# Two score levels of the first units in other PSUM banks, first loads on two queues, set-up spread over engines, orders set anew

**Profiler page.** How to read it: one execution, slowest core, us unless ns; L and a number is a source line. 1 busy time by engine, 2 the same in 40 slices (tenths; PEclk the granted TensorE clock), 3 DMA queues, 4 the chain that set the end, 5 groups by cost and what they waited for, 6 DMA issues and landing times.

```text
span 800.9 us, 25806 instructions
## 1 busy us (share of the span) xinstructions
PE 750.8 (94%) x10624; PEld 637.6 (80%) x10624; DVE 496.6 (62%) x1079; ACT 441.4 (55%) x966; POOL 151.5 (19%) x241
## 2 busy tenths in 40 slices
PE   2478999999989999999999999999999999999997
PEld 2357878888878888888888888788888888888886
DVE  8596886974657846646756655756655862543333
ACT  5586784864654755554754564654663763333222
POOL 3333230331312311220321220321220210000000
PEclk9998999999999999999999999999999999999999
DMA  7424566548336452373353273454273243253652
GB/s 230 139 68 126 176 230 235 183 175 300 130 105 225 129 194 89 99 263 138 100 183 130 81 250 119 145 173 145 70 260 121 76 151 124 82 194 128 219 187 98
DMA packets 34021, 125.54 MB, mean 157 GB/s; under 512 B 5104, under 2 KB 10608, under 8 KB 33904
## 3 DMA queue, kind: packets, MB, share of 16 engines
q1 hardware_dynamic: 33712, 123.79, 45.5%
q10 hardware_dynamic: 192, 0.10, 0.0%
HBM read 105.39 MB, written 17.30 MB: 153 GB/s over the span
## 4 chain that ended last, share of the span: by engine, by line
PE 87%; DVE 4%; issue 3%; DMA 2%; ACT 2%; SPq 1%; POOL 0%; DVEq 0%; ACTq 0%; POOLq 0%
PE acc L664 25%; PE hid L649 24%; PE flex L601 12%; PE flex L632 12%; PE flex L531 4%; PE flex L615 3%; PE flex L571 2%; PE flex L546 2%; PE flex L558 2%; DMA x_t<-x_t 1%; PE flex L582 1%; PE flex L510 1%; PE flex L535 1%; ACT att L1031 1%; DVE r_t L808 1%
## 5 line engine op out<-in xcount | busy, mean ns | idle before, releaser
L664 PE MATMUL acc<-g_hi,w 128*128 128x512 f32 (+1 forms) x624 | 201.1, 382 | 1.6 <-DVE g_lo L897 1.1
L649 PE MATMUL hid<-y_hi,w 128*128 128x512 f32 (+1 forms) x624 | 201.1, 380 | 0.5 <-ACT act L1031 0.3
L893 DVE TENSOR_TENSOR act<-act 128x512 f32<-128x512 f32 (+1 forms) x104 | 68.3, 657 | 143.8 <-ACT g_hi L1031 143.7
L1258 POOL TENSOR_TENSOR k_t<-k_t,w_up 128x256 f32<-128x256 f32 x120 | 82.7, 706 | 284.5 <-PE flex L531 248.7
L664 PEld LDWEIGHTS acc<-g_hi,w 128*128 128x128 f32 x624 | 114.9, 188 | 24.2 <-issue 1.7
L649 PEld LDWEIGHTS hid<-y_hi,w 128*128 128x128 f32 x624 | 115.8, 189 | 22.8 <-issue 1.1
L1031 ACT ACTIVATE r_right<-r_t 64x256 f32<-64x256 f32 x240 | 100.1, 417 | 35.7 <-DVE r_t L808 32.7
L1031 ACT ACTIVATE act<-hid 128x512 f32<-128x512 f32 (+1 forms) x104 | 58.6, 564 | 108.5 <-PE hid L649 107.8
L649 PE MATMUL hid<-y_lo,w 128*128 128x512 f32 (+1 forms) x312 | 117.0, 375 | 0.0
L664 PE MATMUL acc<-g_lo,w 128*128 128x512 f32 (+1 forms) x312 | 116.9, 375 | 0.0
L632 PE MATMUL flex<-ln_hi,out_hi 128*128 128x256 f32 x288 | 81.1, 282 | 0.5 <-DVE ln_lo L877 0.5
(11 more groups left out here) (107 smaller groups left out, 1190.1 us busy)
## 6 DMA issues: line engine op xcount, KB each, us to landing
w<-split_w SPq DMA_DIRECT2D x88, 768.0 KB, 4.5
split_w<-w SPq DMA_DIRECT2D x16, 768.0 KB, 5.2
k_t<-in_kT SPq DMA_DIRECT2D x11, 512.0 KB, 5.3
w_t<-in_wT SPq DMA_DIRECT2D x11, 512.0 KB, 6.2
r_t<-in_rT SPq DMA_DIRECT2D x11, 512.0 KB, 5.6
v_n<-in_vN SPq DMA_DIRECT2D x12, 384.0 KB, 4.1
out<-o_stage SPq DMA_DIRECT2D x5, 768.0 KB
o_stage<-in_w2in SPq DMA_DIRECT2D x16, 192.0 KB, 2.7
```

The source lines that it names most:

```text
L649: last = mm(hid[:, cols], w2[:, step % RING, w, k * P:(k + 1) * P], y[:, k, cols], start=n == 0, stop=n == len(terms) - 1)
L664: last = mm(acc[:, d, cols], w2[:, step % RING, w, rows], gx[:, step % 2, cols], start=j == 0 and n == 0, stop=j == final and n == 2, skip ...
L893: e.tensor_tensor(act[:, step % 2, cols], act[:, step % 2, cols], act[:, step % 2, cols], ALU.mult).then_inc(g_ready, 1)
L1258: e.tensor_tensor(halves(k_t[K_BUF[l + 1]][:, half(h)], l)[:, :, 0, :], left, right_w, ALU.mult).then_inc(k_ready[h], 1)
```

**Timings so far.**

| | us |
|---|---|
| median of 3 runs | 802.0 (796.19, 802.0, 804.18) |
| the profiled execution's own time | 802.63 |
| its span, first to last instruction | 800.9 |
| PE busy (10,624 matmuls, and as many weight loads beside them) | 750.8, 94% |
| DVE busy | 496.6, 62% |
| ACT busy | 441.4, 55% |
| POOL busy | 151.5, 19% |
| chain that ended last, share of PE | 87% |

**Computes.**

```python
for t in range(S):                                   # S = 768, D = 48
    cur = einsum('bhd,bhe->bhde', u[None] * kt, vt)
    y[:, :, t] = einsum('bhd,bhde->bhe', rt, state + cur)
    state = wt[:, :, :, None] * state + einsum('bhd,bhe->bhde', kt, vt)
# first MLP, d_ff = 1024
h = x @ w_in; sm = softmax(h); solu = h * sm
ln = (solu - mean) / sqrt(var + 1e-6) * g_ln
x = ln @ w_out
# second MLP, d_ff = 2048
out = maximum(x @ w_in2, 0) ** 2 @ w_out2
```

**Patch.** It has six parts.

1. `score_bank`: in units 0 and 1 the scores of levels 2 and 3 go to `hid` (half 0) and `acc` 2 (half 1) instead of `flex`. So in these units level 2 no longer waits for DVE to have taken levels 0 and 1, and level 4 waits for level 1's scores instead of level 3's. The first `up` and the first `down` get a wait for the last of these scores.
2. First loads: `w` of both halves and `rO` of half 0 are issued by ACT, the others by SP.
3. Set-up: one part of `r_right` is cleared by POOL. `eps` is made by ACT. The masks become work with a place of its own: POOL makes them after its first `carry_k`, DVE reduces them just ahead of the first scores.
4. Pieces 2, 3 and 4 are each loaded only when level 1, 2 or 3 of half 0 is through PE. v of unit 0 comes behind them.
5. Unit 0's `carry` of level 5 is left out: it only served `read_state`, which unit 0 doesn't have. `r_count` makes up for it. In unit 2, SP's wait before the load of r changes accordingly.
6. All five tables of orders have other numbers.

The diff, with one row each of two tables and without what only repeats:

```diff
-    {"load_w": 2, "load_odd": 6, "load_k": 1, "repack": 7, "load_r": 5, "load_v": 9, "load": {5: 0, 6: 3, 7: 4, 8: 8}},
+    {"load_w": 2, "load_odd": 5, "load_k": 3, "repack": 6, "load_r": 0, "load_v": 7, "load": {5: 1, 6: 4, 7: 8, 8: 9}},
 ...
-    {"level": ((1, 2), (6, 4), (7, 9), (8, 11), (10, 13), (12, 14)), "bonus": (0, 3), "k_natural": 15, "output": 16, "state": 17, "read_state": 5},
+    {"level": ((3, 0), (4, 6), (5, 9), (8, 11), (10, 13), (12, 14)), "bonus": (2, 7), "k_natural": 15, "output": 16, "state": 17, "read_state": 1},
 ...
-INITIAL = 8
+INITIAL = 6
 ...
+def r_count(u, l):
+
+    return level_count(u, l) - (1 if u else 0)
 
 ...
+        def score_bank(u, l, h):
+
+            if u < G and l // 2 == 1:
+                return acc[:, KD - 1] if h else hid[:, :]
+            return flex[:, h]
 ...
                 sp.dma_start(r_t[0][:, half(h)], rT[0][:, half(h)]).then_inc(r_in[0] if h else r_first, 16)
                 if h == 0:
                     sp.dma_start(u_rows[:, :], uT).then_inc(u_loaded, 16)
-                sp.dma_start(w_t[:, half(h)], wT[0][:, half(h)]).then_inc(w_in if h else w_first, 16)
-                for i in range(2):
-                    cols = slice(h * HC // 2, (h + 1) * HC // 2)
-                    sp.dma_start(r_right[half_rows(i), i, 0, cols], rO[0, half_rows(i), cols]).then_inc(ro_in if h else ro_first, 16)
+            for i in range(2):
+                cols = slice(HC // 2, HC)
+                sp.dma_start(r_right[half_rows(i), i, 0, cols], rO[0, half_rows(i), cols]).then_inc(ro_in, 16)
             sp.dma_start(gain[:, :], gcol).then_inc(gain_loaded, 16)
             for n in range(STAGES):
+                if n > 1:
+                    sp.wait_ge(level_mm[0], n)
                 load_piece(n)
-                if n == 1:
-                    load_v(0)
+            load_v(0)
 ...
                     if l % 2:
                         pe.wait_ge(side_ready[h], level_count(u, l // 2, 3))
-                    else:
+                    elif u >= G:
                         pe.wait_ge(level_taken[h], scores_taken(u, l - 1))
+                    elif l == 4:
+                        pe.wait_ge(level_taken[h], scores_taken(u, 1))
+                    elif u:
+                        pe.wait_ge(level_taken[h], scores_taken(u - 1, l + 1))
 ...
-                            last = mm(flex[block_rows(q % 2 * 2 + n), h, c:c + BK], left[:, o:o + BK],
+                            last = mm(score_bank(u, l, h)[block_rows(q % 2 * 2 + n), c:c + BK], left[:, o:o + BK],
 ...
+                if step == 0:
+                    pe.wait_ge(level_taken[0], scores_taken(G - 1, 3))
 ...
+                if step == 0:
+                    pe.wait_ge(level_taken[1], scores_taken(G - 1, 3))
 ...
                 v.wait_ge(level_mm[h], level_count(u, l | 1))
+                if u == 0 and l == 0:
+                    v.wait_ge(masks_ready, 1)
 ...
+            def masks(u):
+
+                v.wait_ge(init_p, 3)
+                for l in range(IN_BK):
+                    pairs, off = P >> (l + 1), P - (2 * P >> (l + 1))
+                    e.reduce_max(mask[:, off // NBK:(off + pairs) // NBK],
+                                 steps_mask[:, off:off + pairs].rearrange("p (n a) -> p a n", n=NBK), AX.X)
+                e.reduce_max(diag_mask[:, :], ident[:, :].rearrange("p (n a) -> p a n", n=NBK), AX.X).then_inc(masks_ready, 1)
 ...
-                        if i == at["carry"][l][h]:
+                        if i == at["carry"][l][h] and (u or l < IN_BK):
 ...
+            e.memset(r_right[half_rows(1), 0, :, :].rearrange("p s n -> p (s n)"), 0.0).then_inc(init_v, 1)
             for i in range(2):
-                e.memset(r_right[half_rows(1 - i), i, :, :].rearrange("p s n -> p (s n)"), 0.0).then_inc(init_v, 1)
                 e.memset(heads[half_rows(i), i:i + 1], 1.0).then_inc(init_v, 1)
                 e.memset(heads[half_rows(1 - i), i:i + 1], 0.0).then_inc(init_v, 1)
             e.memset(att[:, :, :, :].rearrange("p x i t -> p (x i t)"), 0.0).then_inc(init_v, 1)
-            e.memset(eps[:, :], -0.5).then_inc(init_v, 1)
-
-            v.wait_ge(init_p, 2)
-            for l in range(IN_BK):
-                pairs, off = P >> (l + 1), P - (2 * P >> (l + 1))
-                e.reduce_max(mask[:, off // NBK:(off + pairs) // NBK],
-                             steps_mask[:, off:off + pairs].rearrange("p (n a) -> p a n", n=NBK), AX.X)
-            e.reduce_max(diag_mask[:, :], ident[:, :].rearrange("p (n a) -> p a n", n=NBK), AX.X).then_inc(masks_ready, 1)
-            v.wait_ge(masks_ready, 1)
+
             v.wait_ge(init_v, INITIAL)
             v.wait_ge(u_loaded, 16)
             for turn in range(3):
 ...
+            for h in range(2):
+                s.dma_start(w_t[:, half(h)], wT[0][:, half(h)]).then_inc(w_in if h else w_first, 16)
+                for i in range(0 if h else 2):
+                    cols = slice(0, HC // 2)
+                    s.dma_start(r_right[half_rows(i), i, 0, cols], rO[0, half_rows(i), cols]).then_inc(ro_first, 16)
+            s.wait_ge(masked, 2)
+            a(eps[:, :], steps_mask[:, 0:1], ACT.Copy, scale=-0.5).then_inc(eps_ready, 1)
             s.wait_ge(init_v, INITIAL)
 ...
+            def masks(u):
+
+                pool.wait_ge(eps_ready, 1)
+                for l in range(IN_BK):
+                    pairs = P >> (l + 1)
+                    cols = steps_mask[:, P - 2 * pairs:P - pairs]
+                    e.affine_select(out=cols, in_=cols, compare_op=ALU.is_ge, fill=0.0, base=0,
+                                    pattern=[[-(2 << l), pairs]], channel_multiplier=1).then_inc(masked, 1)
+                    pool.wait_ge(masked, l + 3)
+                    last = e.affine_select(out=cols, in_=cols, compare_op=ALU.is_ge, fill=0.0, base=(1 << l) - 1,
+                                           pattern=[[2 << l, pairs]], channel_multiplier=-1)
+                last.then_inc(init_p, 1)
 ...
+            e.memset(r_right[half_rows(0), 1, :, :].rearrange("p s n -> p (s n)"), 0.0).then_inc(init_p, 1)
```

More of the change, by code:

```diff
@@ L102 @@
[L102 to L104 removed]
+    {"bonus": (0, 3), "carry": ((1, 5), (4, 7), (6, 10), (11, 15), (16, 18), (23, 33)), "w_products": 2, "scores": ((9, 13), (12, 19), (14, 21), (17,
+     22), (20, 24)), "output": 30, "state": 32, "x_low": 34, "piece": {0: 25, 1: 26, 2: 27, 3: 28, 4: 29, 5: 31}, "masks": 8},
```

171 lines of the change are left out of this document (83 added, 88 removed).

**Estimate beforehand.** PE's matmul count bounds 240 to 790 us; gains lie in earlier idle time. Start 5.3 + unit 1 2.7 + later 1.0 = 9.0 us off 802.63 (793.6) or the median (793.0); forecast 793.5 us, range 786 to 802.

**Outcome.** New time over old: 0.994, so faster.

| | before | after |
|---|---|---|
| median of 20 executions each, us | 801.1 (795.64 to 805.18) | 796.3 (790.65 to 802.23) |
| ratio | | 0.994, 95% 0.9916 to 0.9964 |
| profiled execution, its span | 802.63, 800.9 | 795.18, 793.5 |

The change makes the kernel 0.6% faster, 4.8 us on the medians: inside the forecast's range of 786 to 802, with the sign that it had, and about half of the 9.0 us of its sum. The range also holds the 801.1 us of the kernel before, so a time inside it says little by itself. One of the 20 executions after took 1054.39 us at a mean granted clock of 0.66 and is left out of the range above and of the ratio. The two profiled executions differ by 7.4 us of span.

What follows compares the result with a forecast made beforehand.

Steps and rivals of the forecast that it cites:

- Where the time is won: Whole kernel: gains lie before 240 us, where PE has idle time; from 240 to 790 us matmul count binds.
- Start, part one: Unit 0's set-up: DVE's first product at about 5.1 us, ACT's first copy of r at 7.1 instead of 9.80.
- the load of r is late next, 4.7 to 5.5 us: Unit 0's set-up: r's landing sets DVE's first product, taken as 5.1 instead of 6.59 us, so 1.5 us won.
- Start, part two: Unit 0's levels: banks remove PE's waits, ACT ends on `att` at 25.0 instead of 30.3; 5.3 us won, bounds 1.8 to 7.4.
- Costs of the start: Unit 0: clearing, `eps` and pacing cost nothing; POOL's masks could slow DVE's products, kept inside the 1.8 us bound.
- Unit 1: Unit 1: 2.7 us won from waits, transposes and clock, less DVE's added work; bounds 6 and -2.
- unit 1 wins nothing: Rival: the banks work, but DVE bounds unit 1 and the clock falls as before; 796 or 797 us, chance 0.26.
- 1.0 + 1.9 - 1.7 + 1.5: Unit 1: DVE's idle time, `solu` transposes moved into a wait, DVE's added work less some hiding, half the clock loss.
- Later: After unit 1, two PE waits for instructions cost 8.5 us; 1.0 us won, bounds 8.5 won and 8.5 lost.
- Both mechanisms: Later units: under new orders PE's waits for instruction packets can vanish or double, each also costing clock.
- where the rival had them: Rival "slower": new orders bring more instruction waits, in units 2 and 3, at 4.3 us each; 812 us, chance 0.10.
- other transfers delay the packets: Later units: PE runs out of instructions where a packet is due within short matmuls and other DMA transfers delay it.

Runs made afterwards that it cites:

- the second profile of before: The kernel before, unchanged, profiled a second time; 801.75 us.
- the run on one queue: The kernel after with all first loads back on SP's queue in the order of before, everything else new; ratio 0.996 to the kernel before.
- the shifted ones: The kernels before and after, each with 128 more do-nothing instructions ahead of PE's first matmul; ratios 1.0282 and 1.0272 to the kernel before.
- the shifted kernel before: The kernel before with 128 more instructions (waits already met) on PE's queue ahead of its first matmul; ratio 1.0282.

**Why the prediction was right, and by how much not.**

- **Where the time is won.** Right: before 240 us. The start wins 4.1 us at h0 in the two first profiles (5.4 against the second profile of before). Part of it is the wait for "issue" of the earlier trace rows, which the kernel after did not have in its profile and three of the runs with new orders had again, at 0.6 to 1.0 us. The forecast had 5.3, with 34.8 for the first matmul of the MLP; it came at 35.95.
- **Start, part one.** The step "the load of r is late next, 4.7 to 5.5 us" failed: I took landing times of one queue for two. The product started at 6.89 because `u_rows` came late, ACT's first copy of r at 8.30 instead of 7.1. The run on one queue had its product at 4.67 and its copy at 6.98, near those figures, but w's second half and the first pieces came 1.1 to 1.2 us later there, and the start was no shorter.
- **Start, part two.** ACT ended on `att` at 27.1 where I took 25.0. From its first copy of r it took 18.8 us, with 16.4 busy; I had 15.8 busy and 17.9 in all. By subtraction 1.2 of the 2.1 us missed are the later beginning, but the run on one queue began at 6.98 and ended on `att` at 27.7, so the beginning alone is not the cause. The one cost that is shown is the pacing, which I had put at nothing: ACT waits 0.95 us for piece 2, and with its work behind `att` ACT ends there 1.0 us sooner. The rest stays open. That the banks take away the waits was right, and they carry the gain: without them none of it is left.
- **Costs of the start.** The cost feared from POOL's masks did not come to DVE: the pair of products took 0.92 us beside them, against 1.53 beside POOL's carry, and 0.88 on one queue, where the masks ran later. POOL paid instead. Masks that overlap a two-input product of DVE took 0.43, 0.39 and 0.64 us, and the same three in the run on one queue, beside none, 0.20, 0.20 and 0.19; it cost nothing, since POOL's next carry waited for PE behind them. The last of the three, after and on one queue:

```profile
8.54 0.64 POOL L1318 TENSOR_SCALAR_AFFINE_SELECT steps_mask<-steps_mask 128x8 f32<-128x8 f32 x1
```

```profile
9.20 0.19 POOL L1314 TENSOR_SCALAR_AFFINE_SELECT steps_mask<-steps_mask 128x8 f32<-128x8 f32 x1
```

- **Unit 1.** This is the term that failed: 2.7 us forecast, 0.1 measured from h0 to h1 (42.30 against 42.42) and 0.6 from h0 to h2. The rival "unit 1 wins nothing", 796 to 797, is what the time says, though with a start smaller than it had and a later part larger. The failed step is the sum of four single terms along PE (1.0 + 1.9 - 1.7 + 1.5). The level passes did move by up to 7.4 us, but softmax and layer norm on DVE and ACT end the unit (2.4 us less work on DVE ahead of them moved h1 by 1.05 us; levels 4.2 us sooner did not), and the low clock stayed for 10.24 us as before. I had written that DVE is the bound there and still counted PE's waits as won. The new order is not without effect, though: under the new start and the new later orders the old one takes 2.0 us more to h1, and unit 2 gives that back.
- **Later.** 1.0 won was forecast. The span from h2 on is 2.6 us shorter in the first pair, 0.7 against the second profile of before, and on average 1.6 over the runs with the new and the old orders (without the shifted ones). Both mechanisms were there: two stalls with their clock went, three smaller ones of 1.0 to 1.5 us came in units 2 and 3, where the rival had them, and none of them cost clock. The forecast's reading that other transfers delay the packets is not borne out as a rule (last section).
- **The sum.** 4.1 + 0.6 + 2.6 = 7.3 us explains the 7.4 of the two profiled spans. The medians say 4.8. The profiled execution of before lies 1.5 us above its median and that of after 1.1 below, which accounts for the difference. There is luck in how near the forecast came: start and unit 1 brought 4.7 us where it had 8.0, the span behind h2 more than its 1.0, and with 128 instructions more ahead of either kernel no gain is left to see (2 us of it because they delay the new start more). The change's 0.6% holds for this place of the packets.

**What to carry to other kernels.**

Before the waits of an engine are counted as won, follow each chain that must end before the stage can, and price the one that comes second: here level passes that finish 4 us sooner were worth nothing, because the layer norm beside them came later. A change of order is also a change of where packets of instructions end; in a kernel tuned by measurement, stalls at the packets' numbers are worth listing before an order is judged, since 128 instructions more can cost 2%. And a second DMA queue is not free where the engines are near full: here it served its own loads 0.9 us sooner and the first one's 2.2 us later.

**What the runs showed of the hardware.**

PE ran out of instructions far more regularly than I had thought: 44 of 44 long gaps at one number within the packets, up to 4.1 us long, and the packet itself took about 1 us once it moved; what varies is when it begins. In the shifted kernel before, the packet needed at 109.95 us began to arrive 5.9 us after PE had passed number 150 of its 256 (the earliest number at which any packet of the 14 profiles began), where the median of that run is 2.1 us. Other transfers can't be the whole reason: the packet needed at 326.53 us began at 324.09, 5.5 us after number 150, and the DMA engines moved nothing in between. The stretch, with their share and rate at its end:

```profile
318.60:324.00 5.40, 5.40 (x139) 4.29 (x126) 4.14 (x10) 4.18 (x11) 2.32 (x4) 1.00 0.00 0
```

What holds such a packet back stays open.

The Trainium skill, Runtime: NRT & Kernel Launch, "Instruction fetch mechanics", has the blocks of 256 instructions and 16 KB, and calls the cost of crossing one "mostly hidden". The first agrees with the trace; the second holds for most packets but not here: 18.5 us of stalls stand in one run, and the measurement decides.

The granted clock fell to 1.2 GHz behind many of these stalls, as the prediction had counted, but their length does not decide it. Of the two drops behind the stalls of the earlier trace rows one came again in the second profile, at 229.4 us for 6.8 us, behind a gap of 2.96 us; the other, behind 1.26 us where it had been 2.34, did not. Gaps of 2.02 us at 113.6 on one queue and 2.30 us at 425.5 in the shifted kernel before brought a drop, while 2.65 us at 361.6 and 2.64 us at 559.8 in that kernel, and all gaps of the kernel after (1.47 us at most), left the clock at 2.4 GHz.
